# An attention, SoLU and expert kernel: the order of short VectorE work, of the splits, and of eight filling stores

### What is the reference?

```python
keep = is_sink | in_window
a = softmax(where(keep, q @ k.T / sqrt(64), -1e9));  x = a @ v
h = x @ w_in;  s = h * softmax(h)
ln = (s - mean(s)) / sqrt(var(s) + 1e-6) * g_ln
x2 = ln @ w_out
expert_idx = argmax(x2 @ w_gate, axis=1)
for e in range(8):
    xe = x2[expert_idx == e]
    out[expert_idx == e] = gate_w * (maximum(xe @ w1[e], 0) @ w2[e])
```

### What was edited?

SyncE reads all eight expert numbers of the order before it waits for the counts, and step 3's load waits for the filling stores of the first two experts instead of all eight; the wait for the other six stands in the loop of the first expert, ahead of step 4's load. `x2_lower(1)` runs ahead of VectorE's routing chain. The four steps of `pick` go to the end of four iterations, one iteration earlier each, behind `keep_prev`; the copy out of PSUM stays ahead of `position`. At the start, `out_low(0)`, `out_low(1)` and `out_high(3)` come later on their engines, and in iteration 1 GpSimd's `split_low` of tile 3 comes after the third `normalise`.

```diff
-        pad_first = sem("pad_first")
+        pad_first = [sem(f"pad_first{i}") for i in range(READY)]
...
+            turns = [sp.value_load(order[0:1, n:n + 1], min_val=0, max_val=E - 1) for n in range(E)]
             sp.wait_ge(pads_at, 1)
             for n in range(E):
-                e = sp.value_load(order[0:1, n:n + 1], min_val=0, max_val=E - 1)
-                first = sp.value_load(padpos[0:1, bass.ds(e, 1)], min_val=0, max_val=(E - 1) * REGION + N)
-                sp.dma_start(routed[bass.ds(first, P), :], padrow[:, :]).then_inc(pad_first if n == 0 else pads_sent, 16)
+                first = sp.value_load(padpos[0:1, bass.ds(turns[n], 1)], min_val=0, max_val=(E - 1) * REGION + N)
+                sp.dma_start(routed[bass.ds(first, P), :], padrow[:, :]).then_inc(pad_first[n] if n < READY else pads_sent, 16)
...
@@ GpSimd, iteration @@
                     normalise(t + 1, 0)
+                    normalise(t + 1, 1)
+                    normalise(t + 1, 2)
                     if i is not None:
                         split_low(t + 2, par, i)
-                    normalise(t + 1, 1)
-                    normalise(t + 1, 2)
                     normalise(t + 1, 3)
...
@@ ScalarE @@
             out_high(2)
-            out_high(3)
             move_lT(0, 0)
             move_x(1)
             move_lT(0, 1)
+            out_high(3)
             iteration(1, 1, 3, True, True, False, 4)
...
-            act.wait_ge(pad_first, 16)
+            act.wait_ge(pad_first[0], 16)
...
             act.wait_ge(xs_meta, 3)
-            act.wait_ge(pads_sent, 16 * (E - 1))
+            act.wait_ge(pad_first[1], 16)
             load_slot(3)
...
                     act.wait_ge(xs_meta, s + 2)
+                    if isinstance(e, int) and e == 0:
+                        act.wait_ge(pads_sent, 16 * (E - READY))
                     with act.If(s < total - 1):
                         load_slot(s + 2)
...
@@ VectorE, iteration @@
-                if t in range(TALLY + 3, TALLY + 7):
-                    pick(t - TALLY - 3)
+                if t == 1:
+                    out_low(1)
                 if att:
                     mask_scores(t + 1, 1, at)
...
+                if row and t - 2 == TALLY:
+                    dve.wait_ge(tallied, 1)
+                    dve.tensor_copy(star[0], XB[0:1, 0, 512 - 2 * E:512 - E]).then_inc(star_step, 1)
+                    n_star[0] += 1
                 if row:
                     position(t - 2, par)
...
                     keep_prev(t + 1, 1)
+                if t in range(TALLY + 2, TALLY + 6):
+                    pick(t - TALLY - 2)
                 if att and i is not None:
...
@@ VectorE, start and end @@
             split_q_low(2, 0)
-            out_low(0)
             lT_lower(0, 0)
             x_low(1)
-            out_low(1)
+            out_low(0)
...
             h_lower(0, 1, HB[:, DM:F])
+            x2_lower(1)
...
             through = nt_f[:, 3, E:2 * E]
-            x2_lower(1)
```

More of the change, by code:

```diff
@@ L52, in pipeline_kernel @@
     YR = 4
+    TALLY = NT // 3 * 2
+    READY = 2
     SCALE = float(D) ** -0.5
@@ L305, in paired @@
             return a - -(-a // NQ)
-        TALLY = NT // 3 * 2
-        READY = 2
         assert TALLY * P >= E * READY * P and TALLY % 2 == 0
@@ L1312, in pick @@
                 if step == 0:
-                    dve.wait_ge(tallied, 1)
-                    star_chain(dve.tensor_copy(star[0], XB[0:1, 0, 512 - 2 * E:512 - E]))
+                    dve.wait_ge(star_step, n_star[0])
                     star_chain(dve.max(star[1], star[0]))
```

### What did one profiled run look like?

The page is one execution under the profiler, slowest core; times in us unless marked ns, Lnnn a source line. Parts: engine busy times, 40 slices in busy tenths (PEclk is TensorE's granted clock), DMA queues, the critical chain, the costliest instruction groups (busy, mean ns, idle before and its releaser), DMA issues.

```text
span 850.7 us, 16750 instructions
## 1 busy us (share of the span) xinstructions
PE 811.2 (95%) x5091; PEld 684.0 (80%) x5092; DVE 488.7 (57%) x1592; ACT 440.0 (52%) x1034; POOL 431.4 (51%) x585
## 2 busy tenths in 40 slices
PE   7779999999999999999999987999999999999995
PEld 5579888888888888888888776888788888888884
DVE  6787887887878887778887641143624141421120
ACT  6755666655666655665565433354726353523221
POOL 7866876778857778686762603030534030310000
PEclk9999999999999999999999998999999999999998
DMA  9522232222323222332016655172846281111110
GB/s 336 209 76 68 97 118 94 76 76 77 110 94 109 77 76 76 110 95 83 26 39 231 226 186 167 59 241 64 287 157 194 68 242 38 26 49 37 43 37 22
DMA packets 38256, 95.64 MB, mean 112 GB/s; under 512 B 4909, under 2 KB 6957, under 8 KB 38192
## 3 DMA queue, kind: packets, MB, share of 16 engines
q1 hardware_dynamic: 30000, 74.88, 26.8%
q0 software_dynamic: 4160, 12.61, 3.9%
q10 hardware_dynamic: 4032, 7.37, 3.0%
HBM read 80.14 MB, written 15.76 MB: 113 GB/s over the span
## 4 chain that ended last, share of the span: by engine, by line
PE 78%; DVE 6%; ACT 4%; POOL 4%; issue 3%; DMA 2%; SPq 2%; ACTq 1%; DVEq 0%; POOLq 0%
PE XB L1630 15%; PE HB L1782 14%; PE HB L1601 13%; PE bank L1805 11%; PE bank L1811 5%; PE bank L1539 3%; PE bank L1791 3%; PE bank L1561 2%; PE bank L1563 2%; PE bank L1524 2%; PE HB L1647 2%; PE bank L1525 2%; DVE LTl L1142 2%; ACT LTh L793 1%; PE bank L1764 1%
## 5 line engine op out<-in xcount | busy, mean ns | idle before, releaser
L648 POOL DMA_INDIRECT out<-yr,ids x28 | 28.3, 1012 | 218.6 <-ACT yr L967 210.7
L731 ACT ACTIVATE prob<-prob,nmax 128x260 f32<-128x260 f32 (+1 forms) x192 | 93.3, 489 | 62.3 <-DVE nmax L1061 62.3
L1403 DVE TENSOR_TENSOR hTl<-bank,hTh 128x512 fp32r<-128x512 f32 x54 | 36.7, 689 | 138.5 <-ACT hTh L961 135.8
L638 POOL TENSOR_TENSOR WL<-est,WH 128x1024 fp32r<-128x1024 f32 x24 | 58.5, 2464 | 59.1 <-ACT WH L843 59.0
L529 POOL TENSOR_TENSOR prob<-prob 128x256 f32<-128x256 f32 x80 | 59.4, 742 | 55.7 <-ACT prob L731 55.3
L533 POOL TENSOR_SCALAR prob<-prob,rinv 128x132 f32<-128x132 f32 (+1 forms) x188 | 68.9, 379 | 33.1 <-DVE rinv L1080 22.8
L1235 DVE TENSOR_TENSOR WL<-est,WH 128x1024 fp32r<-128x1024 f32 x40 | 50.1, 1286 | 43.9 <-ACT WH L843 43.7
L955 ACT ACTIVATE hbuf<-HB 128x512 f32<-128x512 f32 x54 | 32.1, 596 | 81.1 <-PE HB L1782 81.1
L1061 DVE CUSTOM_DVE_ANT_0 prob<-bank,mask 128x260 f32<-128x260 f32 (+1 forms) x192 | 70.2, 401 | 3.8 <-PE bank L1525 2.6
L967 ACT ACTIVATE yr<-bank,gates 128x512 f32 (+1 forms) x28 | 19.3, 688 | 100.9 <-PE bank L1811 95.3
L843 ACT CAST WH<-est 128x1024 fp32r<-128x1024 f32 x64 | 63.2, 1045 | 13.8 <-issue 13.4
(11 more groups left out here) (207 smaller groups left out, 2045.1 us busy)
## 6 DMA issues: line engine op xcount, KB each, us to landing
est<-w SPq DMA_DIRECT2D x64, 512.0 KB, 5.0
kraw<-kT SPq DMA_DIRECT2D x24, 528.0 KB, 3.7
qraw<-qT SPq DMA_DIRECT2D x24, 512.0 KB, 4.5
xs<-routed ACTq DMA_DIRECT2D x28, 257.0 KB, 2.7
vt<-v SPq DMA_DIRECT2D x24, 256.0 KB, 2.6
routed<-padrow SPq DMA_DIRECT2D x8, 257.0 KB, 3.1
wst<-w_in SPq DMA_DIRECT2D x4, 512.0 KB, 7.1
parked<-w_outT SPq DMA_DIRECT2D x4, 512.0 KB, 9.2
```

Of the source, the lines that this page charges most:

```text
L731: act.activation(prob[:, h, scored(a)], prob[:, h, scored(a)], ACT.Exp, bias=nmax[:, h:h + 1], scale=-1.0, accum_out=esum[:, h, 0:1]).then ...
```

### How fast was the old version?

| what | before |
|---|---|
| median of three runs | 850.63 us |
| the profiled execution | 852.42 us, span 850.7 us |
| granted TensorE clock over the span | 0.99 of full speed |
| busy: TensorE, VectorE, ScalarE, GpSimd | 811.2, 488.7, 440.0, 431.4 us |
| SyncE reaches the first filling store's two number loads | at 487.47 us |
| the eight filling stores | issued from 489.08 us, the last lands at 506.71 us |
| est loads of the third expert, first issue | at 504.94 us |
| TensorE ready for the rows of step 3 | at 510.68 us |

### Did it help?

Faster: a run takes 1.2% less time than it did.

The kernel after takes 841.11 us (median of four runs, 840.17 to 842.07) against 850.27 us for the kernel before (849.45 to 850.83): a ratio of 0.9882 with a 95% interval of 0.9866 to 0.9898. (The two medians alone differ by 9.2 us, or 1.08%; the ratio stands for 1.18%, 10.0 us. The two agree within the interval.) The profiled execution took 840.17 us, with a span of 838.5 us against 850.7 us.

The account below looks back on a forecast made before the run. TensorE was taken to bound the kernel; 7.5 + 1.3 + 1.9 + 2.0 = 12.7 us gave 837.9 us, stated as 838.5 us since part of the start may be lost to the next wait; range 835.0 to 844.0 us.

Parts of the forecast that it names:

- Step 3: Experts' rows: load issued near 501 us, ahead of most weight loads, ends TensorE's wait and slow restart; 7.5 us back.
- The feared opposite: Third expert's weights run ahead of these rows, wait grows from 5.1 to about 10 us; 854 us; slower, chance 0.02.
- The shorter store loop alone: SyncE's loop of filling stores: shortening it alone gives little of the 7.5 us; it frees the weight queue sooner.
- `x2_lower` ahead of the routing chain: VectorE before the routing chain: running it earlier removes TensorE's wait for x2l, 1.3 us.
- The pick: Between two groups of scores; moved behind `keep_prev` into VectorE's wait for the norm, it removes three nmax waits, 1.9 us.
- The start: Start of kernel: moved split gives 1.5 us, earlier lower parts 1, `out_low(1)` takes 0.5 back; 2.0 us.

### Why was the prediction right in sum and wrong in two of its steps?

The forecast was 838.5 us, a gain of 12.1 us, with 835.0 to 844.0 us as the range; measured were 841.11 us and a gain of 9.2 us. The main cause of the gain is the load of step 3's rows: it had been issued only after the last of eight filling stores, at 507.45 us, behind the third expert's weight loads, and TensorE stood still 5.1 us for it and restarted at half its clock. With both parts that act on it put back (the short loop of stores and the wait on two of them), the kernel took 848.47 us instead of 841.11; by the ratios to the kernel before the gain fell from 1.18% to 0.29% of the time, so they carry 7.6 us.

- Step 3 was put at 7.5 us. The traces of before and after differ by 8.14 us there, the kernel after and the one with both parts put back by 7.6 us (ratios) and 7.2 us (traces). Right, in size and in what the earlier load does. The feared opposite, that the third expert's weight loads would run ahead of these rows in full, did not happen: in the kernel after two of the four were issued ahead of the load, which landed after 2.7 us. Each part alone, added to the kernel before, saved 5.1 to 5.5 us by the ratios (0.994 and 0.9935), though by the traces each removed all 8.1 us. The load's own duration varies (8.24 us in the traced execution of before, 5.85 us in that of the kernel with both parts put back, each behind four weight loads), and the traced execution of before was 2.2 us over its kernel's median; a shorter load in most executions would explain the rest, which is argued and not shown.
- "The shorter store loop alone would give little of this." Wrong. With the reads of the eight expert numbers put ahead and nothing else, the stores were issued in 9.37 us instead of 14.86, the load went out at 502.10 us with all eight landed, and the wait was gone: 844.59 us against 849.91. The prediction had not multiplied the read of one number by the stores and held the sum against the time at which the buffer comes free. With either part the load is bound by that, 1.4 us after TensorE begins its transposes out of the buffer, and no longer by the stores. Either cure was enough alone.
- `x2_lower` ahead of the routing chain was put at 1.3 us and gave 1.49 us from tile 23 to step 2 by the traces. It was not run alone. In all three executions of kernels with the old place that stretch is 28.1 us, and in all five with the new one 26.6 to 26.7 us.
- The pick was put at 1.9 us, the sum of three waits in the table, and gave 3.5 us by the traces of before and after and, when it alone was put back, 3.4 us by trace and 3.0 us by time (844.12 us). The mechanism was right and the term mis-sized: the table counts a wait from the modelled end of the work before it, which hides the part of the gap in which running products would have overlapped, and one of the four steps cost 0.6 us with no wait listed. The pick does fit into VectorE's wait for the norm: that wait shrank from 1.66 us to 1.23 us at the first step and stayed positive.
- The start was put at 2.0 us: 1.5 us from GpSimd's division running ahead of the key split, 1 us from earlier low parts, less 0.5 us. This step failed. With the whole start put back as it was, the kernel took 840.90 us, no difference from 841.11. Low parts came earlier (first product of tile 1 at 43.38 us instead of 44.52) and the second product of tile 0 at 53.07 us instead of 55.52, but 2.7 us were lost in it again, waiting for the low part of w_out. The key split, moved, ran beside VectorE's `out_low(3)`, a low part of w_out, and stretched it from 1.4 to 3.58 us; then the clock fell (0.74 on average from 60 to 66 us). With the split alone put back the kernel took 837.84 us. So the other moves of the start are worth about 3 us (837.84 against 840.90) and this one loses them. How the 3 us divide between waits and clock is open: the clock stayed up in the one trace with the split put back, but it also did so in one of the four with the whole start in its old order, and fell in the other three. The prediction had asked what the split no longer delays and not what it would now run beside.

That the sum came within 2.6 us is in part luck. The pick gave 1.1 to 1.6 us more than its term and the start 2.0 us less. The gains found one by one (7.4 us at step 3, 3.0 us for the pick and nothing for the start by time, 1.5 us for `x2_lower` by trace) add up to 11.9 us, where the medians differ by 9.2 us and the ratio gives 10.0 us; with intervals of 1 to 2 us on either side of each ratio, that remainder is not settled.

The Trainium skill says in "GPSIMD Engine Reference", § 1. Specifications, that GpSimd's interfaces to SBUF are shared with VectorE and that there is contention with VectorE instructions that have two SBUF inputs. Both instructions here do (`wso` and `WOH`; `kraw` and `KH`), and the trace agrees: 3.58 us beside the split, 1.4 us without it. The second of the two VectorE instructions did not end until 0.55 us after the split had.

The view by stretches of the kernel before (us; busy us of TensorE, its weight loads, VectorE, ScalarE and GpSimd; the granted clock; DMA share and GB/s) shows TensorE busy for 0.66 us of 510 to 515 us and then a granted clock of 0.50, that is its lower level, 1.2 GHz:

```profile
510.00:515.00 5.00, 0.66 (x4) 0.42 (x4) 0.00 (x0) 1.05 (x2) 0.38 (x1) 0.84 0.80 312
515.00:520.00 5.00, 4.26 (x14) 3.75 (x15) 2.23 (x5) 1.52 (x3) 0.00 (x0) 0.50 0.01 3
```

That an idle array is let down to 1.2 GHz is what the Trainium skill says in "TensorE: Matmul & The Clock Gate", § Part 1: The HAM clock gate; the trace agrees. The sixteen products behind the wait took 4.91 us, against 3.90 us for the same sixteen one step later.

### What carries over to other kernels?

A load that waits for a series of stores can be bound by how fast one sequencer issues them, as here with 2.1 us from store to store: multiply what the loop does per store by their number and compare that with the time at which the load's buffer comes free, before making the wait finer; either may be enough. A move that takes an instruction out of one engine's way puts it beside something else: look at what VectorE does beside a GpSimd instruction in its new place, and move it only if that work is not awaited. A stall can cost more than its line in the table of waits (at the first step of the pick the iteration was 0.81 us longer and the wait listed 0.53 us); take the distance between the same two starts in disturbed and undisturbed iterations.

### What did the runs show that was not expected?

- Reading one of the two numbers in SyncE's loop ahead shortened the issue of eight stores from 14.86 to 9.37 us, 0.8 us for each of the seven steps between them, more than the traced pieces of such a read suggest: the chain of before has them at 0.27 and 0.15 us, and 0.65 us from the start of the read to the start of the next one:

```profile
489.51 0.27 SPq L445
489.81 0.15 SPq L445
...
490.16 0.50 SPq L446
```

- Two VectorE instructions took 3.58, 3.58 and 3.58 us in three executions in which GpSimd's split of 128x1056 ran beside them, and 1.41 to 1.42 us in the five in which it didn't.
- The same code of the start reached tile 1's second product at 73.39 to 76.06 us in four executions: the start varies more from one execution to the next than everything between tile 1 and tile 17 (292.20 to 292.51 us in eight executions). The 73.39 us is the one execution of the four in which the clock did not fall between 54 and 60 us.
